# Tanh gates, attention between the first chunk's up products, and paired attention mixes, in a fused attention and gated-convolution kernel

## The edit

- `probs_t` has four buffers instead of two.
- PE's mixes come in pairs: `close(step)` does nothing after an even step and both mixes after an odd one. This holds for all 80 steps.
- Chunk 0's up products use banks 0 to 3, twice each; `up(0, m)` waits for `gated(0, m-4)`. Steps 12 to 17 stand in beats 2 to 7 of chunk 0, steps 18 and 19 run packed before beat 9. In these beats ACT does the turned copies first and the exps after the centre tap. Step 11 is no longer marked by `last_of_run`.
- `down` of chunk 0 begins with the first parts of outputs 0 and 1, then their second parts.
- POOL rounds panels 4 to 7 in beats 0 to 3 of chunk 0, ahead of `g1_low`, and splits panels 10 and 11 in beats 10 and 14 of chunk 1. DVE makes the low halves of panels 4 to 7 in beats 0 to 7 of chunk 0.
- The Sigmoids become Tanh of half the argument: Relu has scale 0.5, `gated` and `val_rows` become a scalar_tensor_tensor (t + 1) * x, and the final copy has scale 0.5.

```diff
+T_RING = 4
+WOVEN = 6
-        probs_t = [place(f"probs_t{r}", [P, 4 * P]) for r in range(2)]
+        probs_t = [place(f"probs_t{r}", [P, 4 * P]) for r in range(T_RING)]
...
+        def up_bank(c, m):
+            return UP_BANK[m] if c > 0 else m % KM
+        def down_of(c, j):
+            n = j - DOWN0
+            if c == 0 and n < KM:
+                return n % 2, n // 2
+            return n // 2, n % 2
...
         def last_of_run(step):
-            return step % STEPS in (FIRST - 1, STEPS - 1)
+            return step % STEPS in (FIRST - 1, STEPS - 1) and step != FIRST - 1
...
         def step_at(c, j):
+            if c == 0 and KW - WOVEN <= j < KW:
+                return FIRST + j - KW + WOVEN
...
-                    if c == 0 and j == VAL0 + 2:
-                        run(slot, close, range(FIRST, STEPS))
+                    if c == 0 and j == VAL0 + 1:
+                        run(slot, close, range(FIRST + WOVEN, STEPS))
...
@@ gpsimd
             def beat(c, j, step):
+                if c == 0 and j < P_VAL - P_OUT:
+                    round_panel(P_OUT + j)
                 if c < CHUNKS and 2 <= j < KW + 2:
                     g1_low(c, j - 2)
-                if c == 0 and j < KW and j % 2 == 1:
-                    round_panel(P_OUT + j // 2)
...
-                if c == 1 and j in (0, 4):
-                    split_panel(P_OUT2 + j // 4)
+                if c == 1 and j in (KW + 2, KW + 6):
+                    split_panel(P_OUT2 + (j - KW) // 4)
...
@@ scalar
-                reach(act, mixed, step - 1)
-                to = probs_t[step % 2]
+                reach(act, mixed, step - T_RING + 1)
+                to = probs_t[step % T_RING]
...
-                act.activation(bank[:, 0:READ], bank[:, 0:READ], ACT.Relu).then_inc(hidden_done, 1)
+                act.activation(bank[:, 0:READ], bank[:, 0:READ], ACT.Relu, scale=0.5).then_inc(hidden_done, 1)
...
-                act.activation(conv[n % DEPTH][:, :], conv[n % DEPTH][:, :],
-                               ACT.Sigmoid).then_inc(gate1_done, 1)
+                act.activation(conv[n % DEPTH][:, :], conv[n % DEPTH][:, :], ACT.Tanh).then_inc(gate1_done, 1)
...
-                act.activation(gate2[:, m, :], gate2[:, m, :], ACT.Sigmoid).then_inc(gate2_done, 1)
+                act.activation(gate2[:, m, :], gate2[:, m, :], ACT.Tanh, scale=0.5).then_inc(gate2_done, 1)
...
             def beat(c, j, step):
-                if step is not None:
+                if step is not None and j < KW:
+                    turned_rows(step)
+                elif step is not None:
                     slot(step)
                 if c < CHUNKS and j < KW:
                     hidden_rows(c, j)
                 if c < CHUNKS and j < KW:
                     center_rows(c, j)
+                if step is not None and j < KW:
+                    exps(step + LOOK - 1)
...
@@ vector
-                if 0 <= step - STEPS + 2 * P_VAL < 2 * P_VAL:
-                    low_of_panel(step - STEPS + 2 * P_VAL)
+                if FIRST - 2 * P_OUT <= step < FIRST:
+                    low_of_panel(step - FIRST + 2 * P_OUT)
...
-                dve.tensor_tensor(conv[n % DEPTH][:, :], banks[UP_BANK[m]][:, at:at + HALF],
-                                  conv[n % DEPTH][:, :], ALU.mult).then_inc(g1_done, 1)
+                dve.scalar_tensor_tensor(out=conv[n % DEPTH][:, :], in0=conv[n % DEPTH][:, :], scalar=1.0,
+                                         in1=banks[up_bank(c, m)][:, at:at + HALF], op0=ALU.add,
+                                         op1=ALU.mult).then_inc(g1_done, 1)
...
                 if j <= KW:
                     up_beat(c, j)
+                if c == 0 and j < 2 * (P_VAL - P_OUT):
+                    low_of_panel(2 * P_OUT + j)
...
@@ tensor
+            def close(step):
+                if step % 2 == 1:
+                    mix(step - 1)
+                    mix(step)
...
-                if bank >= KM:
+                if c == 0:
+                    reach(pe, g1_done, m - KM + 1)
+                elif bank >= KM:
                     attention_left(c - 1, bank)
...
-                    down(c, (j - DOWN0) // 2, (j - DOWN0) % 2)
+                    down(c, *down_of(c, j))
...
-            walk(slot, mix, beat)
+            walk(slot, close, beat)
```

More of the change, by code:

```diff
@@ L425, in slot, with turned_rows @@
             def slot(step):
+                turned_rows(step)
+                if step + LOOK - 1 < ALL_STEPS:
+                    exps(step + LOOK - 1)
+            def turned_rows(step):
                 _, t, _ = where(step)
                 act.wait_ge(turned, step + 1)
-                reach(act, mixed, step - 1)
-                to = probs_t[step % 2]
+                reach(act, mixed, step - T_RING + 1)
+                to = probs_t[step % T_RING]
                 if 0 < t < FULL:
@@ L441, in slot @@
                 act.copy(to[0:SUB, 2 * P:3 * P], t_ps[0:SUB, P:2 * P]).then_inc(copied, 1)
-                if step + LOOK - 1 < ALL_STEPS:
-                    exps(step + LOOK - 1)
             def close(step):
@@ L456, in hidden_rows @@
             def hidden_rows(c, m):
-                bank = banks[UP_BANK[m]]
+                bank = banks[up_bank(c, m)]
                 act.wait_ge(up_done, KW * c + m + 1)
-                act.activation(bank[:, 0:READ], bank[:, 0:READ], ACT.Relu).then_inc(hidden_done, 1)
+                act.activation(bank[:, 0:READ], bank[:, 0:READ], ACT.Relu, scale=0.5).then_inc(hidden_done, 1)
             def center_rows(c, m):
@@ L467, in center_rows @@
                 reach(act, g1_lo_done, n - DEPTH + 1)
-                act.activation(conv[n % DEPTH][:, :], banks[UP_BANK[m]][:, at:at + HALF], ACT.Copy,
+                act.activation(conv[n % DEPTH][:, :], banks[up_bank(c, m)][:, at:at + HALF], ACT.Copy,
                                scale=taps1[:, 1, m:m + 1]).then_inc(center_done, 1)
@@ L505, in out_rows @@
                 reach(act, y_stored[n % Y_RING], 16 * (n // Y_RING))
-                act.copy(y_sb[n % Y_RING][:, :], banks[out_bank(c, m)][:, 0:HALF]).then_inc(y_kept, 1)
+                act.activation(y_sb[n % Y_RING][:, :], banks[out_bank(c, m)][:, 0:HALF], ACT.Copy,
+                               scale=0.5).then_inc(y_kept, 1)
             def beat(c, j, step):
-                if step is not None:
+                if step is not None and j < KW:
+                    turned_rows(step)
+                elif step is not None:
                     slot(step)
@@ L520, in beat @@
                     g2_high(c - 1, j - VAL0)
-                if c < CHUNKS and DOWN0 <= j < OUT0 and j % 2 == 1:
-                    x2_high(c, (j - DOWN0) // 2)
+                if c < CHUNKS and DOWN0 <= j < OUT0 and down_of(c, j)[1] == 1:
+                    x2_high(c, down_of(c, j)[0])
                 if out_of(c, j):
@@ L650, in side_tap @@
                 dve.scalar_tensor_tensor(
-                    out=out, in0=banks[UP_BANK[m]][:, at + skip_first:at + HALF - skip_last],
+                    out=out, in0=banks[up_bank(c, m)][:, at + skip_first:at + HALF - skip_last],
                     scalar=taps1[:, tap, m:m + 1], in1=out, op0=ALU.mult, op1=ALU.add).then_inc(
@@ L674, in val_rows @@
                 dve.wait_ge(gate2_done, n + 1)
-                dve.tensor_tensor(gate2[:, m, :], banks[val_bank(c, m)][:, 0:HALF], gate2[:, m, :],
-                                  ALU.mult).then_inc(g2_done, 1)
+                dve.scalar_tensor_tensor(out=gate2[:, m, :], in0=gate2[:, m, :], scalar=1.0,
+                                         in1=banks[val_bank(c, m)][:, 0:HALF], op0=ALU.add,
+                                         op1=ALU.mult).then_inc(g2_done, 1)
             def g2_low(c, m):
@@ L801, in mix @@
                 subs = len(halves_of(t))
-                turned_probs = probs_t[step % 2][:, :].rearrange("p (j a h i) -> p a j h i", a=2, j=2, h=2)
+                turned_probs = probs_t[step % T_RING][:, :].rearrange("p (j a h i) -> p a j h i", a=2, j=2, h=2)
                 for j in range(2 - blocks, 2):
@@ L854, in up @@
                 b, half = c // 2, c % 2
-                at, bank = first_row(half), UP_BANK[m]
+                at, bank = first_row(half), up_bank(c, m)
                 if m == 0:
@@ L894, in down @@
                     else:
-                        pe.wait_ge(g1_done, UP_BANK.index(m) + 1)
+                        pe.wait_ge(g1_done, KM + m + 1)
                 for k in range(KM * part, KM * part + KM):
```

## What the kernel has to compute

```python
def attention(q, k, v):                       # window 128, causal, linear bias
    scores = q @ k.T / 8 + bias; scores[~mask] = -1e9
    attn = exp(scores - max(scores)); attn /= sum(attn) + 1e-9
    return attn @ v
def stage1(x):
    h = relu(x @ w_in)
    gate = sigmoid(sum_k conv_w[k] * h_padded[k : k + S])
    return (h * gate) @ w_out
def stage2(x):
    gate = sigmoid(sum_k conv_w2[k] * x_padded[k : k + S])
    return (gate * (x @ w_val)) @ w_out2
```

## Baseline

| | us |
|---|---|
| median of 3 runs (468.93 to 470.31) | 470.3 |
| the profiled execution | 470.26 |
| its span, first to last instruction | 468.5 |
| PE busy | 442.6 (94%) |
| DVE busy | 320.3 (68%) |
| ACT busy | 297.1 (63%) |
| POOL busy | 82.3 (18%) |

### One profiled run, no edit

The page is one execution under the profiler, slowest core; times in us unless marked ns, Lnnn a source line. Parts: engine busy times, 40 slices in busy tenths (PEclk is TensorE's granted clock), DMA queues, the critical chain, the costliest instruction groups (busy, mean ns, idle before and its releaser), DMA issues.

```text
span 468.5 us, 9674 instructions
## 1 busy us (share of the span) xinstructions
PE 442.6 (94%) x3376; PEld 410.3 (88%) x3376; DVE 320.3 (68%) x1128; ACT 297.1 (63%) x916; POOL 82.3 (18%) x116
## 2 busy tenths in 40 slices
PE   4888579997999999999999999999999999999997
PEld 3668558996889998999889998999889998899997
DVE  7795895976685767757776667847778475847760
ACT  3686953386667975398566976488666876377132
POOL 3310990044000220013000230014000140004000
PEclk9999857999999999999999999999999999999999
DMA  8865102001211012011210112121211100010002
GB/s 212 222 199 214 45 15 78 1 1 45 69 47 38 25 46 68 27 49 46 70 45 27 37 25 67 37 62 42 57 45 44 36 2 1 2 50 2 1 14 88
DMA packets 38928, 25.81 MB, mean 55 GB/s; under 512 B 22752, under 2 KB 35040, under 8 KB 38880
## 3 DMA queue, kind: packets, MB, share of 16 engines
q1 hardware_dynamic: 38880, 25.20, 18.7%
HBM read 20.47 MB, written 4.72 MB: 54 GB/s over the span
## 4 chain that ended last, share of the span: by engine, by line
PE 81%; DVE 7%; ACT 5%; issue 2%; DMA 1%; POOL 1%; SPq 1%; DVEq 0%; ACTq 0%
PE bank L827 20%; PE bank L828 20%; PE bank L829 20%; PE bank L808 8%; PE bank L778 8%; PE bank L788 6%; DVE probs L597 1%; DMA k_all<-k_t 1%; DVE probs L565 1%; ACT conv L468 1%; DVE gate L706 1%; DVE conv L650 1%; DVE w_lo L620 1%; ACT conv L474 1%; ACT bank L459 1%
## 5 line engine op out<-in xcount | busy, mean ns | idle before, releaser
L827 PE MATMUL bank<-g_hi,w_hi 128*128 128x288 f32 x384 | 121.2, 316 | 0.0
L827 PE MATMUL bank<-x_hi,w_hi 128*128 128x290 f32 (+1 forms) x384 | 114.3, 298 | 3.7 <-DVE x_lo L640 1.4
L828 PE MATMUL bank<-g_lo,w_hi 128*128 128x288 f32 x384 | 114.0, 297 | 0.0
L828 PE MATMUL bank<-x_lo,w_hi 128*128 128x290 f32 (+1 forms) x384 | 113.6, 296 | 0.0
L829 PE MATMUL bank<-g_hi,w_lo 128*128 128x288 f32 x384 | 113.6, 296 | 0.0
L829 PE MATMUL bank<-x_hi,w_lo 128*128 128x290 f32 (+1 forms) x384 | 113.3, 295 | 0.0
L389 POOL TENSOR_TENSOR g_lo<-conv,g_hi 128x288 fp32r<-128x288 f32 x64 | 51.9, 812 | 330.7 <-ACT g_hi L482 330.7
L650 DVE SCALAR_TENSOR_TENSOR conv<-bank,taps,conv 128x288 f32<-128x288 f32 (+1 forms) x128 | 65.5, 513 | 53.6 <-ACT conv L468 53.4
L420 ACT ACTIVATE probs<-probs,neg_max 128x192 f32<-128x192 f32 (+2 forms) x144 | 62.0, 432 | 28.9 <-DVE neg_max L565 28.4
L827 PEld LDWEIGHTS bank<-x_hi,w_hi 128*128 128x128 f32 x384 | 72.4, 188 | 4.6 <-DVE conv L658 1.8
L827 PEld LDWEIGHTS bank<-g_hi,w_hi 128*128 128x128 f32 x384 | 72.8, 190 | 0.8 <-issue 0.5
(11 more groups left out here) (49 smaller groups left out, 542.9 us busy)
## 6 DMA issues: line engine op xcount, KB each, us to landing
w_raw<-panels SPq DMA_DIRECT2D x12, 512.0 KB, 5.9
y_t<-y_sb SPq DMA_DIRECT2D x32, 144.0 KB, 1.7
q_tile<-q_t SPq DMA_DIRECT2D x32, 128.0 KB, 3.0
k_all<-k_t SPq DMA_DIRECT2D x16, 256.0 KB, 3.7
v_tile<-v_tiles SPq DMA_DIRECT2D x16, 256.0 KB, 2.7
q_tile<-q_t SPq DMA_DIRECT2D x8, 64.0 KB, 2.4
k_all<-k_t SPq DMA_DIRECT2D x4, 128.0 KB, 2.6
v_tile<-v_tiles SPq DMA_DIRECT2D x4, 128.0 KB, 3.0
```

The costliest lines, as they stand in the source:

```text
L827: pe.matmul(out, w_hi[:, p, col:col + P], hi(k), start=start, stop=False)
L828: pe.matmul(out, w_hi[:, p, col:col + P], lo(k), start=False, stop=False)
```

## A guess before measuring

PE was taken to wait for others for about 90 us and to be the time itself for some 350 us. Pairs -9.0, chunk 0 -3.5, chunk 1 -2.75 and tail +0.3 took 470.26 to 455.3 us, own range 451 to 459.

## On the chip

Change in run time: -1.4%.

The changed kernel takes **461.7 us** (median of 4 runs, 460.9 to 463.2) beside 470.3 for the kernel before (468.9 to 470.8): ratio 0.986, 95% interval 0.982 to 0.990. It is faster, but by 8.6 us and not by 15. In a second set of runs it was 460.5 beside 469.4, ratio 0.984 (0.977 to 0.990). The profiled execution took 460.86 us, its span 459.1; before 470.26 and 468.5.

What follows compares the result with a forecast made beforehand.

Steps and rivals of the forecast that it cites:

- the term of the pairs, -9.0: PE-bound part, steps 20 to 79: 30 pairs of mixes save 0.30 us each, with no new wait; bounds 0 and -9.6.
- rival A: Pairs stall: PE reaches the turn 0.68 us early and waits for DVE each beat; 464.3 us, half of it 460; chance 0.12.
- the woven loop: Chunk 0: a loop through PE, ACT and DVE sets the time, 8.2 us per two beats; down(0) starts at 72.0.
- The front: Before chunk 0's woven beats: shifted by +1.3 us through POOL's moved roundings and a later tile end; bounds -0.5 and +2.
- The fall of the clock round the start of down(0): Chunk 0: PE's hole before down(0) lowers the clock, half speed for 1.7 us worth of down; bounds 0 and 3.5.
- the 2.75: Chunk 1: moving POOL's panel split behind the up beats removes PE idles of 1.31 and 1.44 us, -2.75 us.
- The +0 for the moved POOL work: Chunk 1: two panels of POOL work beside DVE in val and first step beats cost 0, bound +2.
- down's new order: Chunk 0: the new order of down's parts only gives g_lo of products 4 to 7 more time; free.
- the tail's +0.3: Tail: gated and val as scalar_tensor_tensor take 0.51 for 0.45, four or five of them uncovered, +0.3 us.
- Rival D: Tanh itself is long, so up beats grow from 0.79 us on; at 1.1 us about 490; chance 0.04.
- rival C: Gates do not share Exp's table, so chunk 0's loop pays loads, 7.7 us on six beats: 463.0; chance 0.05.
- Rival B: Clock stays low through chunk 0's woven beats, PE wanting up to 5.5 us per beat: 461.3; chance 0.10.

Runs made afterwards that it cites:

- the late x_lo: Changed kernel, with DVE's tile-end x_lo inside woven beats put after the next slot's two normalises: 457.25 us, ratio 0.977 to the kernel before.
- the split early: Changed kernel with x_lo delayed and PE's hole filled, POOL's splits of panels 10 and 11 back in beats 0 and 4 of chunk 1: 457.2 us.
- Sigmoid back: Changed kernel with Sigmoid gates again, Relu and last copy without scale, gated and val as tensor_tensor: 475.4 us, ratio 1.015 to the kernel before.
- the gate first: Changed kernel with x_lo delayed and PE's hole filled, ACT doing the gate ahead of the exps in chunk 0's woven beats: 453.8 us.
- down's old order: Changed kernel with x_lo delayed and PE's hole filled, chunk 0's down in the order of before: 452.9 us, ratio 0.965.
- the filled hole alone: Changed kernel with 22 more matmuls, results overwritten later, on PE ahead of turn 19: 458.5 us, ratio 0.980 to the kernel before.
- both edits: Changed kernel with x_lo after the next slot's normalises and 22 more matmuls ahead of turn 19: 454.1 us, ratio 0.971 to the kernel before.
- the later low halves: Both edits plus gate ahead of exps, with DVE making the last four low halves (panels 6 and 7) after steps 18 and 19: 453.4 us.

## Looking back

### Why the prediction was wrong

**The step that failed is "I take no new wait" in the term of the pairs, -9.0.** It brought 3.6. The reasons given were totals of idle time and, under rival A, "in the rows read PE shows no idle ahead of a turn or a mix in a full beat". That is true and says nothing: a turn with a mix of 0.59 in front of it can't show how late its normalise is. The row that mattered was DVE's, not PE's: the end of each normalise against the start of its turn. At the second turn of six tiles that margin was 0.25 us, and 0.68 was taken away; the trace of before has these margins. With it went 3.9 us. I had asked what would be late next and named the right two engines, and the milder half of rival A, 4.5 us, was near in price; but I gave the whole of A 0.12, and it has a wait at every second turn where six of thirty had a long one. Second, the size: over all 30 pairs it is 0.25 us each, not 0.30, another 1.5 us, because full tiles were taken for all.

**Chunk 0 came out better by 1.4 us, with errors that cancel and some luck.** Two beats of the woven loop took 7.9 us from turn 13 to turn 15 and 7.4 to turn 17, where I had 8.2 and 7.1. Turn and scores were put at 0.90; there they are 0.58 at step 13 and 0.64 at step 17, for scores run three steps ahead, and steps 16 to 19 have one half. down(0) started at 69.85, not 72.0. But the form of the loop was wrong in part: the exps do not lie on it in most beats (0.4 us in all), DVE's whole work does in the later ones. The front did not lose its 1.3 us (up(0) 37.57 against 37.66). Of POOL's two early roundings only one fell among DVE's busy steps (at 25.4, behind that of panel 4), the other waited for its panel until 36.2. And PE's first instructions reached their short times earlier: four score instructions take 1.49 us at 12.46 and 0.82 at 14.09, in the kernel before still 1.11 at 16.78 (the granted clock reads 1.00 there in both). The fall of the clock round the start of down(0) was forecast at 1.7 us with a bound of 3.5; it was 3.1. The luck is in the execution that was profiled: before's chunk 0 had 20.5 us at the lower clock. In the two runs that keep its old order and add only the pairs, without and with the late x_lo, up(1) starts at 86.35 and 87.26 us, not at 90.02, with 10.2 and 13.6 us at the lower clock; the changed kernel has 85.15 with 6.8. So only a part of the 4.9 us is shown to be the new order's.

**Chunk 1.** The split's move was worth 2.0 us, near the 2.75; a wait of 1.3 us for DVE is left. The +0 for the moved POOL work was a little too low: the two normalises of 64 columns that end this wait last 1.05 us at 105.00, with a rounding on POOL from 105.37 on, and 0.66 in the run with the split early, where no rounding stands there. What I had called free, down's new order, cost 0.85. Missing in the sum was a look at who takes up the first output.

One reading of the slices was off too, without a term that hangs on it: PE shows 9 in slices 7 to 9, 7 in the tenth (the idles of chunk 1's up beats), and 9 from the eleventh.

**The small ones.** The scalar_tensor_tensor of the gate with one operand in PSUM costs what the tensor_tensor did (446 ns beside 450), Tanh what Sigmoid did (436 beside 437), and Relu with its scale what it did without (397). Groups by line of the changed kernel, to be laid beside the earlier trace rows:

```profile
L685 DVE SCALAR_TENSOR_TENSOR conv<-conv,bank 128x288 f32<-128x288 f32 x64 | 28.6, 446 | 5.5 <-ACT conv L498 5.3
L498 ACT ACTIVATE conv<-conv 128x288 f32<-128x288 f32 x64 | 27.9, 436 | 6.1 <-DVE conv L677 6.0
...
L483 ACT ACTIVATE bank<-bank 128x290 f32<-128x290 f32 x64 | 25.4, 397 | 17.4 <-PE bank L865 17.0
```

My 0.51 was the price of the side taps, whose scalar is a column per partition. So the tail's +0.3 was 0. Rival D fell with the second line, rival C with the single table load (its price of 7.7 us was too low, as Sigmoid back shows); the Trainium skill's listing (ScalarE: Activation LUTs, Table sets: the hidden batching unit) of tanh in exp's set was right, as the single load of this trace shows. Rival B did not occur: the granted clock was 1.00 through the woven beats.

**What stands**: the direction, the place of each gain, the idles that went, the clock's fall. Of the 5.5 us that are missing between the profiled executions, 3.9 go with the x_lo that stands ahead of normalise, 1.5 are the size of the pairs and 1.75 chunk 1, half of it down's order; the 1.4 of chunk 0 and the 0.3 of the tail stand against them. Where the 1.5 went is in part read, not tried: no run takes the waits at turns 41 and 61 away.

### What to carry to other kernels

When a change takes work away from in front of a waiting instruction, read the margin of the thing it waits for (end of the producer against start of the consumer, for each position in the tile), not the idle of the consumer: idle shows only the waits that are not covered. When a consumer is put off, look at once at what may now be put off with it; the late x_lo was made possible by the pairs and was worth more than they were by themselves. And a function's table decides whether two stages can be woven with gain: here the same order with Sigmoid took 475.4 us, more than the kernel before, which does not weave them.

### What the chip showed that I had not expected

Filling an idle of 2.73 us with 22 matmuls whose results are thrown away made the profiled kernel 3.1 us faster: the clock stayed up, and the stage behind it is bound by PE. Filling an idle of 4.98 us with 36 of them, ahead of steps in which PE waits for DVE, changed nothing; the clock fell there all the same, 6 us later. The clock can fall without a long idle: in the profile of the late x_lo it fell at 32.2 us for 3.4 us, in the packed steps of the front, which have no PE idle above 2.1 us in that profile. In the profiles of the gate first, the early split and down's old order it fell for 3.4 us between 22 and 28 us; in those of the filled hole alone, of both edits and of the later low halves it did not. Time and clock go together in the scatter: the kernel before has two groups 4 us apart, and the kernel with the gate first took 452.8 and 453.2 at 1.000, 454.4 and 455.2 at 0.996. Between kernels with the filled hole the spread of four runs is 0.6 to 2.8 us.
